# One of two chunks of the first output projection as three rounded products, with its low part made by transfers

## What was changed

Of the two chunks in a slot, the even one is still projected by a float32 matmul. For the odd one the weights are split once into a rounded high part (also negated) and a negated low part. In each slot VectorE writes `g_neg`, the negated rounded activations; SyncE issues a transfer that copies the activations into `g_lo`, and GpSimd one that adds `g_neg` to it, which leaves the low part. TensorE then makes three rounded products. The lags of the first projection and of the second layer grow by two slots, and a second group of slots is unrolled ahead of the loop. Two ScalarE instructions take their scale and bias from a register or a constant in place of a column in memory. SyncE's stores of the output and its loads of the queries move into the list of slots.

```diff
-LAG_OUT1 = 3
-LAG_HID2 = 12
+LAG_OUT1 = 5
+LAG_NEG = 2
+LAG_HID2 = 14
 LAG_SQ = LAG_HID2 + 1
-LAG_OUT2 = 14
+LAG_OUT2 = 16
+LEAD = 2 * BODY
+G_BUFS = 4
+W1_SPLIT_SLOT = 2
...
+        def as_register(eng, name, column):
+            reg = eng.alloc_register(name)
+            eng.reg_load(reg, column[0:1, :].bitcast(I32))
+            return reg
+
+        wout1_odd = wout1_sb[:].rearrange("p (o two) d -> p o two d", two=2)[:, :, 1, :]
+
+        def ring_count(tile, j, lag):
+            return tile(lag, 0) * (16 * PAIRS // G_BUFS) + 16 * ((j - lag) % PAIRS // G_BUFS + 1)
...
         # SyncE, in each slot
+                n = first + R_BUFS - 1
+                if R_BUFS <= n < Q_STEPS:
+                    load_q(n)
+                if runs(first, LAG_NEG):
+                    gb = (j - LAG_NEG) % G_BUFS
+                    sp.wait_ge(gneg_ready, at(1 - LAG_NEG))
+                    sp.dma_start(g_lo[:, gb, :].bitcast(F32), ubuf[:, (j - LAG_NEG) % U_BUFS, 1, :]).then_inc(g_copied[gb], 16)
+                if runs(first, LAG_OUT2) and last_of_tile(j, LAG_OUT2):
+                    store_y(tile(LAG_OUT2, 0), (j - LAG_OUT2) % BODY // PAIRS)
...
         # TensorE, the first projection
-                    for c in range(2):
-                        mm = nc.tensor.matmul(acc1[:, 0:TILE], wout1_sb[:, 2 * po + c, :], ubuf[:, (j - LAG_OUT1) % U_BUFS, c, :],
-                                              start=(po == 0 and c == 0), stop=(po == PAIRS - 1 and c == 1))
-                    mm.then_inc(out1_done, 1)
+                    x = acc1[:, 0:TILE]
+                    nc.tensor.matmul(x, wout1_sb[:, 2 * po, :], ubuf[:, (j - LAG_OUT1) % U_BUFS, 0, :], start=(po == 0), stop=False)
+                    pe.wait_ge(gneg_ready, at(1 - LAG_OUT1))
+                    nc.tensor.matmul(x, wout1_neg_hi[:, po, :], g_neg[:, gb, :], start=False, stop=False)
+                    nc.tensor.matmul(x, wout1_neg_lo[:, po, :], g_neg[:, gb, :], start=False, stop=False)
+                    pe.wait_ge(glo_ready[gb], ring_count(tile, j, LAG_OUT1))
+                    nc.tensor.matmul(x, wout1_hi[:, po, :], g_lo[:, gb, :], start=False, stop=(po == PAIRS - 1)).then_inc(out1_done, 1)
...
         # ScalarE
-                                         scale=A3, bias=A2).then_inc(u_ready, 1)
+                                         scale=a3, bias=A2).then_inc(u_ready, 1)
...
-                    nc.scalar.activation(q, q, ACT.Ln, scale=B1_SAFE, bias=c_den[:, 0:1]).then_inc(ln_ready, 1)
+                    nc.scalar.activation(q, q, ACT.Ln, scale=b1_safe, bias=DEN_BIAS).then_inc(ln_ready, 1)
...
+                if first == W1_SPLIT_SLOT:
+                    act.wait_ge(wout1_landed, 16)
+                    nc.scalar.activation(wout1_hi[:], wout1_odd, ACT.Copy).then_inc(wout1_hi_ready, 1)
+                    act.wait_ge(wout1_hi_ready, 1)
+                    nc.scalar.activation(wout1_neg_hi[:], wout1_hi[:].bitcast(F32), ACT.Copy, scale=-1.0).then_inc(wout1_neg_hi_ready, 1)
...
         # VectorE, first in each slot
+                if runs(first, LAG_NEG):
+                    gb = (j - LAG_NEG) % G_BUFS
+                    dve.wait_ge(g_ready, at(1 - LAG_NEG))
+                    if first >= LAG_NEG + G_BUFS:
+                        dve.wait_ge(out1_done, at(1 - LAG_NEG - G_BUFS))
+                    nc.vector.tensor_scalar(g_neg[:, gb, :], ubuf[:, (j - LAG_NEG) % U_BUFS, 1, :], -1.0, None,
+                                            ALU.mult).then_inc(gneg_ready, 1)
...
         # GpSimd, after the squaring
+                if runs(first, LAG_NEG):
+                    gb = (j - LAG_NEG) % G_BUFS
+                    pool.wait_ge(g_copied[gb], ring_count(tile, j, LAG_NEG))
+                    pool.sem_inc(lo_begun, 1)
+                    nc.gpsimd.dma_start(g_lo[:, gb, :].bitcast(F32), g_neg[:, gb, :].bitcast(F32),
+                                        accum_op=ALU.add).then_inc(glo_ready[gb], 16)
...
+                if first == W1_SPLIT_SLOT:
+                    pool.wait_ge(wout1_hi_ready, 1)
+                    nc.gpsimd.tensor_tensor(wout1_neg_lo[:], wout1_hi[:].bitcast(F32), wout1_odd, ALU.subtract).then_inc(wout1_neg_lo_ready, 1)
```

More of the change, by code:

```diff
@@ L30 @@
 F32R = mybir.dt.float32r
+I32 = mybir.dt.int32
 D = 128
@@ L90 @@
 Q_STEPS = TILES // 2
-assert Q_STEPS == LAG_HID2 + 1
+assert Q_STEPS <= LAG_HID2
 def build(nc, qT, kT, v, v_rest, agT, w_in1, w_out1, a, b, w_in2, w_out2, s2, b2, outT):
@@ L139, in build @@
         wout1_sb = sb("wout1_sb", [128, CHUNKS, D])
+        wout1_hi = sb("wout1_hi", [128, PAIRS, D], F32R)
+        wout1_neg_hi = sb("wout1_neg_hi", [128, PAIRS, D], F32R)
+        wout1_neg_lo = sb("wout1_neg_lo", [128, PAIRS, D], F32R)
+        g_neg = sb("g_neg", [128, G_BUFS, TILE], F32R)
+        g_lo = sb("g_lo", [128, G_BUFS, TILE], F32R)
         wout2_sb = sb("wout2_sb", [128, CHUNKS, D])
@@ L145, in build @@
         bias2 = sb("bias2", [128, 1])
-        c_den = sb("c_den", [128, 1])
         q_first = sb("q_first", [D, TILE])
@@ L208, in build @@
         ln_ready, inv_ready, g_ready, out1_done = sem("ln_ready"), sem("inv_ready"), sem("g_ready"), sem("out1_done")
+        gneg_ready, lo_begun = sem("gneg_ready"), sem("lo_begun")
+        g_copied = [sem(f"g_copied{i}") for i in range(G_BUFS)]
+        glo_ready = [sem(f"glo_ready{i}") for i in range(G_BUFS)]
+        wout1_hi_ready, wout1_neg_hi_ready, wout1_neg_lo_ready = sem("wout1_hi_ready"), sem("wout1_neg_hi_ready"), sem("wout1_neg_lo_ready")
         x1_ready, x1_hi_ready, x1_lo_ready = sem("x1_ready"), sem("x1_hi_ready"), sem("x1_lo_ready")
@@ L221, in peeled @@
                 slot(lambda k: n + k, lambda k: 2 * (n + k), lambda lag, k: (n - lag) // PAIRS + k, n, n % BODY)
-            for n in range(BODY):
+            for n in range(LEAD):
                 peeled(n)
-            with eng.Fori(1, SLOTS // BODY - 1) as i:
+            with eng.Fori(LEAD // BODY, SLOTS // BODY - 1) as i:
                 base, base2, tile0 = eng.snap(i * BODY), eng.snap(i * (2 * BODY)), eng.snap(i * (BODY // PAIRS))
@@ L228, in run_slots @@
                     slot(lambda k, j=j: base + (j + k), lambda k, j=j: base2 + 2 * (j + k),
-                         lambda lag, k, j=j: tile0 + ((j - lag) // PAIRS + k), BODY + j, j)
+                         lambda lag, k, j=j: tile0 + ((j - lag) // PAIRS + k), LEAD + j, j)
             for n in range(SLOTS - BODY, SLOTS + LAG_OUT2):
@@ L299, in _, with counted, store_y, slot @@
             sp.dma_start(w_in2_sb[:], w_in2).then_inc(win2_landed, 16)
-            for n in range(R_BUFS, 8):
-                load_q(n)
             sp.dma_start(wout2_sb[:], w_out2.rearrange("p (c d) -> p c d", c=CHUNKS)).then_inc(wout2_landed, 16)
[L303 to L308, removed]
             for k in range(2):
                 sp.sem_inc(y_stored[k], 16)
-            with sp.Fori(0, TILES // 2) as i:
-                for k in range(2):
-                    store_y(i * 2 + k, k)
+            def counted(x):
+                return x if isinstance(x, int) else sp.snap(x)
+            def store_y(t, buf):
+                at_col, made = counted(t * TILE), counted(t + 1)
+                sp.wait_ge(y_out_ready, made)
+                sp.dma_start(outT[:, bass.ds(at_col, TILE)], y_out[:, buf, :]).then_inc(y_stored[buf], 16)
+            def slot(at, at2, tile, first, j):
+                n = first + R_BUFS - 1
[7 more added lines that the diff above has]
+                    store_y(tile(LAG_OUT2, 0), (j - LAG_OUT2) % BODY // PAIRS)
+            run_slots(sp, slot)
             for k in range(2):
@@ L434, in slot @@
                     po = (j - LAG_OUT1) % PAIRS
+                    gb = (j - LAG_OUT1) % G_BUFS
                     pe.wait_ge(g_ready, at(1 - LAG_OUT1))
@@ L437, in slot @@
                         pe.wait_ge(wout1_landed, 16)
+                        pe.wait_ge(wout1_hi_ready, 1)
+                        pe.wait_ge(wout1_neg_hi_ready, 1)
+                        pe.wait_ge(wout1_neg_lo_ready, 1)
                         pe.wait_ge(aw_lo_ready, 4)
@@ L447, in slot @@
                         pe.wait_ge(aw_lo_ready, first + 1)
-                    q_step(first)
-                    if first == LAG_HID2 - 1:
-                        q_step(Q_STEPS - 1)
+                    if first < Q_STEPS:
+                        q_step(first)
                 if COLSUM_SLOT <= first < LAG_HID2:
@@ L562, in _ @@
             act.wait_ge(b1_safe_ready, 1)
+            a3 = as_register(act, "a3", A3)
+            b1_safe = as_register(act, "b1_safe", B1_SAFE)
             def slot(at, at2, tile, first, j):
@@ L599, in slot @@
                     q_exp(tile(0, 2), tile(0, 1))
-                if first < LAG_HID2:
+                if first < Q_STEPS:
                     q_copy(first)
-                    if first == LAG_HID2 - 1:
-                        q_copy(Q_STEPS - 1)
+                if first == W1_SPLIT_SLOT:
```

(2 more changed lines are left out.)

## The computation

```python
def _attn_ref(q, k, v, agents):
    ...
    a2k = sm(agents, k)
    agent_v = a2k @ v
    q2a = sm(q, agents)
    return (q2a @ agent_v).astype(np.float32)

def _moe_ref(x, w_in, w_out, a, b):
    h = x @ w_in
    h2 = h * h
    h3 = h2 * h
    P = a[0] + a[1] * h + a[2] * h2 + a[3] * h3
    Q = 1.0 + np.abs(b[0]) * np.abs(h) + np.abs(b[1]) * h2
    g = P / (Q + 1e-06)
    return (g @ w_out).astype(np.float32)

def _moe2_ref(x, w_in, w_out, s, b):
    h = x @ w_in
    r = np.maximum(h, 0.0)
    g = s * (r * r) + b
    return (g @ w_out).astype(np.float32)
```

## Where the time went without the edit

| what | value |
|---|---|
| time, median of 3 runs | 1228.17 us (1227.99 to 1229.02) |
| profiled execution: its own time, its span | 1228.92 us, 1227.1 us |
| TensorE busy, matmuls | 1208.0 us (98% of the span) |
| TensorE busy, weight loads | 767.8 us (63%) |
| VectorE busy | 1030.4 us (84%) |
| ScalarE busy | 1093.0 us (89%) |
| GpSimd busy | 481.5 us (39%) |
| granted TensorE clock, mean | 0.994 |
| chain that ended last | TensorE 93%, VectorE 4%, the rest 1% or less each |

### Its profile

How to read it: one execution, slowest core, us unless ns; L and a number is a source line. 1 busy time by engine, 2 the same in 40 slices (tenths; PEclk the granted TensorE clock), 3 DMA queues, 4 the chain that set the end, 5 groups by cost and what they waited for, 6 DMA issues and landing times.

```text
span 1227.1 us, 14141 instructions
## 1 busy us (share of the span) xinstructions
PE 1208.0 (98%) x4401; PEld 767.8 (63%) x4401; DVE 1030.4 (84%) x1033; ACT 1093.0 (89%) x1225; POOL 481.5 (39%) x300
## 2 busy tenths in 40 slices
PE   8889999999999999999999999999999999999998
PEld 2767666666666666666666666666666666666665
DVE  3698989888988988988898898898889889888850
ACT  4489999999999999999999999999999999999973
POOL 0002444344434434434443443444344344344345
PEclk9899999999999999999999999999999999999999
DMA  8840000000000000000000000000000000000000
GB/s 316 298 128 25 1 9 9 0 8 8 0 8 8 0 8 8 8 0 8 8 0 8 8 0 8 8 8 0 8 8 0 8 8 8 0 8 9 1 9 16
DMA packets 8891, 30.06 MB, mean 24 GB/s; under 512 B 1128, under 2 KB 5032, under 8 KB 6952
## 3 DMA queue, kind: packets, MB, share of 16 engines
q1 hardware_dynamic: 8872, 29.82, 6.7%
HBM read 23.42 MB, written 6.39 MB: 24 GB/s over the span
## 4 chain that ended last, share of the span: by engine, by line
PE 93%; DVE 4%; issue 1%; DMA 1%; ACT 1%; SPq 0%; POOL 0%; DVEq 0%; ACTq 0%
PE acc L498 27%; PE acc L442 26%; PE hid L470 7%; PE hid L472 7%; PE hid L471 7%; PE hid L430 7%; PE hid L431 7%; PE acc L364 1%; PE hid L340 1%; DVE work L742 1%; DVE work L730 1%; DVE work L760 1%; PE hid L348 1%; DMA work<-kT 0%; PE hid L325 0%
## 5 line engine op out<-in xcount | busy, mean ns | idle before, releaser
L802 POOL TENSOR_TENSOR work<-work 128x960 f32<-128x960 f32 x208 | 371.4, 1786 | 528.7 <-DVE work L760 516.0
L442 PE MATMUL acc<-work,wout_sb 128*128 128x480 f32 x832 | 371.8, 569 | 3.1 <-DVE work L760 3.1
L498 PE MATMUL acc<-work,wout_sb 128*128 128x480 f32 x832 | 368.3, 565 | 0.7 <-DVE bias L755 0.7
L730 DVE TENSOR_TENSOR work<-work,hid 128x960 f32<-128x960 f32 x208 | 240.0, 1154 | 86.4 <-ACT work L575 83.9
L760 DVE SCALAR_TENSOR_TENSOR work<-work,coef 128x960 f32<-128x960 f32 x208 | 252.4, 1214 | 34.0 <-ACT work L597 34.0
L742 DVE SCALAR_TENSOR_TENSOR work<-work,coef_den 128x960 f32<-128x960 f32 x208 | 264.1, 1270 | 0.0
L735 DVE SCALAR_TENSOR_TENSOR work<-work,coef,hid 128x960 f32<-128x960 f32 x208 | 252.5, 1214 | 6.5
L589 ACT ACTIVATE work<-work,c_den,coef_den 128x960 f32<-128x960 f32 x208 | 248.6, 1195 | 2.0 <-DVE work L742 2.0
L594 ACT ACTIVATE work<-hid 128x960 f32<-128x960 f32 x208 | 203.4, 978 | 50.2 <-PE hid L472 50.2
L575 ACT ACTIVATE work<-hid,coef 128x960 f32<-128x960 f32 x208 | 240.7, 1157 | 0.0
L470 PE MATMUL hid<-x_hi,win_hi 128*128 128x480 f32 x416 | 237.5, 571 | 0.0
(11 more groups left out here) (92 smaller groups left out, 618.3 us busy)
## 6 DMA issues: line engine op xcount, KB each, us to landing
outT<-y_out SPq DMA_DIRECT2D x26, 240.0 KB, 2.0
work<-v SPq DMA_DIRECT2D x6, 1024.0 KB, 7.1
work<-qT SPq DMA_DIRECT2D x12, 480.0 KB, 3.5
work<-kT SPq DMA_DIRECT2D x5, 1024.0 KB, 7.4
w_in_sb<-w_in SPq DMA_DIRECT2D x2, 1024.0 KB, 12.9
wout_sb<-w_out SPq DMA_DIRECT2D x2, 1024.0 KB, 6.7
work<-kT SPq DMA_DIRECT2D x2, 256.0 KB, 3.5
work<-kT SPq DMA_DIRECT2D x1, 512.0 KB, 6.1
```

What stands on the lines that cost most here:

```text
L442: mm = nc.tensor.matmul(acc1[:, 0:TILE], wout1_sb[:, 2 * po + c, :], ubuf[:, (j - LAG_OUT1) % U_BUFS, c, :], start=(po == 0 and c == 0), s ...
L498: mm = nc.tensor.matmul(acc2[:, 0:TILE], wout2_sb[:, 2 * po + c, :], rbuf[:, (j - LAG_OUT2) % R_BUFS, c, :], start=(po == 0 and c == 0), s ...
L730: nc.vector.tensor_tensor(u, u, h, ALU.mult).then_inc(v_ready, 1)
L802: nc.gpsimd.tensor_tensor(r, r, r, ALU.mult).then_inc(sq_ready, 1)
```

## Timing with the edit

About level: a run takes 0.27% more time than it did.

| what | before | after |
|---|---|---|
| time, median of 10 runs | 1228.56 us (1225.24 to 1231.10) | 1231.56 us (1229.55 to 1235.60) |
| ratio to before, 95% interval | | 1.0027 (1.0014 to 1.0040) |
| profiled execution: its own time, its span | 1228.92 us, 1227.1 us | 1230.27 us, 1228.4 us |
| TensorE busy, matmuls | 1208.0 us (98%) | 1185.9 us (97%) |
| VectorE busy | 1030.4 us (84%) | 1134.4 us (92%) |

The kernel became slower by 0.27%: 3.0 us. The head of the page after says which engine held the end.

The account below looks back on a forecast made before the run. TensorE, busy 98% of the span, was taken to set the slots' pace. Saving 33 us, less 10 for bubbles, 8 for lags and 2 for splitting weights, gave 13 us less: about 1215 us, range 1198 to 1250 us.

Parts of the forecast that it names:

- TensorE's steady slots: First projection on TensorE: one chunk as three rounded products saves 0.16 us a slot, 33 us over 208 slots.
- bubbles between TensorE and VectorE: In the slots: both engines end almost level at about 5.3 us, leaving small bubbles of 0.05 us a slot, 10 us.
- larger lags: Two second-layer-only slots at the end, about 3 us each, and two more leading slots paced by VectorE: 6 to 8 us.
- weights' split: Splitting the weights once, into high and low parts, costs about 2 us.
- The negation costs 0.42 us and VectorE has 0.58 us of slack in a slot: Each slot: 0.32 us for 480 columns plus 0.1 us wait, against VectorE's 0.58 us idle, mostly for ScalarE.
- The way to be slower: Negation and GpSimd's squaring start together; VectorE paces at 5.6 us a slot or more, about 1265 us; slower by over 0.2%: 0.27.
- The transfers are hidden: Two 240 KB transfers have three slots between negation and use; GpSimd, 39% busy, can issue one: no cost.

## Looking back

### Why the prediction was wrong

The forecast was 1215 us, 13 us faster; the kernel takes 1231.6 us, 3.0 us more than before. **The main cause: the gain of TensorE's steady slots, about 27 us, is real but was spent in two places where GpSimd holds VectorE, and on a longer fill (the leading slots, up to the end of the first tile's first projection). Making GpSimd's squaring wait for the new negation, one line, brought the changed kernel from 1231.6 to 1218.8 us, and leaving out GpSimd's two weight subtractions as well brought it to 1210.6 us.**

| term | forecast | measured | from |
|---|---|---|---|
| TensorE's steady slots | -33 us | -27 us | from the first tile's end of the first projection to the last's: 1083.1 us before, 1056.1 us with the squaring made to wait for the negation |
| bubbles between TensorE and VectorE | +10 us | +12.8 us | squaring made to wait for the negation: 1231.6 to 1218.8 us |
| larger lags | +6 to 8 us, 8 in the sum | +6.0 us | float32 products put back, lags kept: 1234.7 against 1228.7 us |
| weights' split | +2 us | +8.2 us | both subtractions left out: 1218.8 to 1210.6 us |
| negation's work outside the steady slots | none | +3.4 us, 1.9 us in the traces | negation left out: 1215.4 against 1218.8 us, hardly clear of noise |
| sum | -13 us | +3.4 us | the times: +3.0 us |

The rows come from different pairs of kernels, each good to two or three microseconds, and the fourth takes out one subtraction that the kernel before has too. So it is partly luck that the sum comes this near to the measured time.

- *TensorE sets the pace, and one chunk as three rounded products saves 0.16 us a slot.* The mechanism held: the chain shows 1.44 us for the two chunks in place of 1.61 us. The size was too large. Per steady tile it was worth 1.12 us (43.58 to 42.46 us) where 8 x 0.16 = 1.28 us was forecast, and it was counted in all 208 slots, though VectorE paces the leading ones. With the products undone and the lags kept the tiles are 43.67 us, 0.09 us longer than before, so part of the difference belongs to the rest of the change; what in it was not settled.
- *The negation costs 0.42 us and VectorE has 0.58 us of slack in a slot.* Right in the steady slots. From one slot to the next VectorE's last instruction is 5.02 us apart in a plain slot after (741.90 to 746.92 us) and was 4.57 us apart in a leading slot before: 0.45 us. With the squaring made to wait, TensorE paced again, and the tiles were no longer than with the negation left out. What the forecast left out is that in the leading slots VectorE has no slack.
- *Small bubbles, 10 us.* **This step failed in its mechanism; that 10 us is near 12.8 us is luck.** It sized the loss as waits between two level engines. With the squaring made to wait the engines are as level as forecast, at 5.3 us a slot, and no such bubbles are left. The loss was something else: in the first slot of each of ten loop passes VectorE reaches the negation 0.13 us after its last instruction in place of 0.04 us, GpSimd's squaring is first by 0.03 us (0.05 us in the first pass), and the negation is held for all of it, 2.02 us in place of 0.41 us. After that VectorE, not TensorE, sets the length of the tile.
- *The way to be slower: the negation and the squaring start together and slow each other, 1265 us.* The right mechanism with the wrong condition. It was priced as happening in every slot; it happens when the squaring is first, in ten slots of 208. The negation is first in all 160 others where the two overlap. The trace of the kernel before has no negation and could not tell who would be first.
- *Splitting the weights once costs 2 us.* **This is the step that missed by most.** It counted no wait of VectorE, though VectorE paces the leading slots. GpSimd's subtraction for the split, 2.64 us, held one instruction of VectorE, which took 4.01 us in place of 1.21 us. An older one of 4.86 us, which had met idle time in the kernel before, now held another, for 5.93 us. Leaving both out gave 8.2 us. In the traces the fill became 9.6 us shorter: 6.3 us of that are the two holds, and the other 3.3 us are waits that stand where TensorE's granted clock was lower in the execution compared (0.50 against 0.96 from 75 to 85 us). What the new subtraction costs alone was not measured; its hold is 2.8 us.
- *The transfers are hidden.* Held in the main: leaving both out brought the time from 1231.6 to 1228.7 us, and the tiles kept their two lengths.

The Trainium skill, "SBUF — State Buffer", section "SBUF: two separate sides", says that VectorE's two-port modes, and its instructions with two inputs in that memory when GpSimd reads there, take a port pair that GpSimd also needs, exclusively and for the whole instruction, and that whoever starts first makes the other wait. The steady slots agree: 0.03 us decided between 0.41 and 2.02 us for the negation, and the VectorE instruction behind the negation, whose second input lies in PSUM, was not longer beside the squaring (1.15 us at 743.48 us). In the fill the order does not agree: by the recorded starts the held VectorE instruction, which has two inputs in that memory, began 0.34 us ahead of the new subtraction (66.74 and 67.08 us) and 0.05 us ahead of the older one (95.54 and 95.59 us), and yet it waited for their ends. Both times GpSimd was still issuing a transfer when it began. Whether that decided it, or the recorded starts are too rough, stays open.

### What to carry to other kernels

When two engines are released by one event and their instructions can hold each other, give them an order: let the longer, less urgent one wait for the shorter. Price such a meeting as the held time multiplied by how often the wrong one is first, and look at loop boundaries: here 0.09 us of lateness in each of ten passes decided it. Work done "once" is not cheap in a leading stretch if it holds the engine that paces it. See what runs beside it, and also which old instructions the change moves next to each other.

### What the runs showed of the hardware that was not expected

- The loser of a meeting waited for the winner's end. The negation, second by 0.03 us, took 2.02 us and ended 0.27 us after the squaring; the squaring, second by 0.06 us, took 2.00 us in place of 1.78 us. A recorded start that is first did not always win: near the end of the kernel with the squaring made to wait, a negation began 0.45 us ahead of a squaring, while GpSimd was issuing a transfer, and was held for 2.82 us.
- TensorE's granted clock was lower in the fill that the change made emptier. From 55 to 125 us TensorE was busy for 63.6 of 70 us at a mean granted clock of 0.95 before, and for 54.6 us at 0.85 after; parts of that stretch were thus granted at the lower level, 1.2 GHz, in place of 2.4 GHz. It also stayed low while TensorE was busy: with the squaring made to wait, TensorE waited 3.3 us up to 74.40 us, and from 75 to 85 us it was busy all the time at 0.50 (32 matmuls); in the changed kernel it was busy 9.99 us there at 0.89 (58 matmuls). In the first of these executions ScalarE then waited 3.76 us for TensorE, and VectorE 3.3 us for ScalarE.
- A transfer of 240 KB that adds into its destination landed in 3.2 us against 2.2 us for the one that copies, and took 0.88 us of GpSimd for its issue; without the 208 of each the tiles had the same two lengths in turn (42.44 and about 43.66 us).
